# Seven products instead of full tiles for the output of the second MLP, in a phase per chunk, with the split of streamed weights shared by two engines

### What is the reference?

```python
def _moe_ref(x, w_in, w_out):            # 512 -> 2048 -> 512
    h = x @ w_in
    g = h * np.cos(h)
    return (g @ w_out).astype(np.float32)

def _moe2_ref(x, w_gate, w_val, w_out, rms_g):   # 512 -> 1536 -> 512
    rms = np.sqrt(np.mean(x * x, axis=-1, keepdims=True) + 1e-06)
    xn = x / rms * rms_g
    g = xn @ w_gate
    silu = g * (1.0 / (1.0 + np.exp(-g)))
    val = xn @ w_val
    return (silu * val @ w_out).astype(np.float32)

def reference(**kwargs):
    attn_out = _attn_ref(**attn_kwargs)
    x = attn_out.transpose(0, 2, 1, 3).reshape(B * S, H * D)
    x = _moe_ref(x=x, **moe_kwargs)
    return _moe2_ref(x=x, **moe2_kwargs)
```

### What was edited?

- The output of the second MLP is made transposed (512 by 2304; the host turns it), from seven products per pair of hidden blocks, like gate and value. A product `down2(c, d)` is six matmuls of 128x384; a chunk has 42 (7 kinds by 6 pairs). They no longer stand between the steps of the up part: two come in its last step, and 40 follow it as a phase of their own.
- The hidden values of a chunk are kept (`aa`). GpSimd makes their sums (`sum0`, `sum1`, `sum4`, `sum2`), ScalarE the high parts and VectorE the low parts, into a ring of six operands (`opd`).
- The weights of the down product are now streamed too: `wsplit` holds 18 groups of seven, not 12, and each is read once a chunk. Three weight sums per step of the first MLP are prepared instead of two, in six buffers instead of three; VectorE makes the low part of one in seven, GpSimd of the others.
- Gate and value products alternate between two PSUM banks each, and the first products of a step are issued ahead of the last ones of the step before.
- VectorE's loop over two chunks of the first MLP is written out.

```diff
@@ -41,7 +41,14 @@
 LASTC = NCH - 1
 RING = 16
 PREP = (0, 1, 5, 3, 2, 4, 6)
-NWP = NP * F2
+HALF2 = F2 // 2
+NF = F2 + HALF2
+NWP = NP * NF
+NDN = NP * HALF2
+NITEM = NP * F2 + NDN
+OPD = 6
+NWPB = 6
+DVE_LOW = (0,)
...
+    aa = at("aa", [P, 2, F2, CH], F32, slots_at + 20 * 4096)
+    opd = at("opd", [P, OPD, 2, CH], F32R, xs_at + 5 * CH * 4)
...
-    CA, CB = ps[:, 1, 0:CH], ps[:, 2, 0:CH]
-    Y2 = [ps[:, i, :] for i in (3, 7, 0, 4, 5, 6)]
+    CA, CB = ([ps[:, b, 0:CH] for b in banks] for banks in ((1, 0), (2, 3)))
+    DA, DB, DC = ps[:, 4:6, 0:CH], ps[:, 6:8, 0:CH], ps[:, 1:3, 0:CH]
     def turn_bank(c, t):
-        return ps[:, 2, :] if c else ps[:, (3, 7)[t % 2], :]
+        return ps[:, 7, :] if c else ps[:, (3, 7)[t % 2], :]
...
+    def up_at(c, f, o):
+        if o < 2:
+            return NITEM * c + (7 * f - 2 + 2 * o if f else o)
+        return NITEM * c + 7 * f + (o if o < 5 else 2 * o - 4)
+    def down_at(c, d):
+        return NITEM * c + NP * F2 + (2 * d - 2 if d < 2 else d)
...
+        def load_item(n, f, o):
             if n >= RING:
                 hold(sp, prod_done, n - RING + 1)
+            elif n == RING // 2:
+                for i in range(NWPB):
+                    hold(sp, wp_stored[i], 16 * NWP // NWPB)
+            sp.dma_start(wu[n % RING][:, :, :].bitcast(F32), wsplit[f, o]).then_inc(wu_in[n % RING], 16)
+        def load_up(c, f, o):
+            load_item(up_at(c, f, o), f, o)
+        def load_down(c, d):
+            o, q = divmod(d, HALF2)
+            load_item(down_at(c, d), F2 + q, o)
...
+        hold(sp, down_done, F1 * LASTC + 10)
+        for i in range(NWPB):
+            hold(sp, wp_stored[i], 16 * -(-2 * NP // NWPB))
+        for c in range(SC):
+            load_up(c, 0, 0)
+            load_up(c, 0, 1)
+            for f in range(F2):
+                for o in (2, 3, 4):
+                    load_up(c, f, o)
+                if f + 1 < F2:
+                    load_up(c, f + 1, 0)
+                else:
+                    load_down(c, 0)
+                load_up(c, f, 5)
+                if f + 1 < F2:
+                    load_up(c, f + 1, 1)
+                else:
+                    load_down(c, 1)
+                load_up(c, f, 6)
...
+            for d in range(2, NDN):
+                load_down(c, d)
...
         def weight_low(f, p):
             n = NP * f + p
-            w = wp[n % 3]
+            w = wp_of(n)
             hold(pool, wphi_ready, n + 1)
-            g.tensor_tensor(w[:, 1], wsrc(f, PREP[p]), w[:, 0].bitcast(F32), ALU.subtract).then_inc(wplo_ready, 1)
-            hold(pool, wplo_ready, n + 1)
...
+        def sum0(c, q):
+            hold(pool, opdlo_ready, NDN * c + q + 1)
+            hold(pool, b_done, F2 * c + 2 * q + 1)
+            g.tensor_tensor(a_quarter(0, 0, q), a_quarter(1, 0, q), a_quarter(0, 0, q), ALU.subtract).then_inc(sum0_ready, 1)
+            hold(pool, sum0_ready, HALF2 * c + q + 1)
+        def sum1(c, q):
+            d = 2 * HALF2 + q
+            hold(pool, prod_done, down_at(c, d - OPD) + 1)
+            hold(pool, b_done, F2 * c + 2 * q + 2)
+            g.tensor_tensor(opd_raw[:, d % OPD, 1, :], a_quarter(1, 1, q), a_quarter(0, 0, q), ALU.subtract).then_inc(sum1_ready, 1)
+        def sum4(c, q):
+            g.tensor_tensor(a_quarter(1, 0, q), a_quarter(1, 1, q), a_quarter(1, 0, q), ALU.subtract).then_inc(sum4_ready, 1)
+        def sum2(c, q):
+            hold(pool, opdlo_ready, NDN * c + HALF2 + q + 1)
+            g.tensor_tensor(a_quarter(0, 1, q), a_quarter(0, 1, q), a_quarter(1, 1, q), ALU.subtract).then_inc(sum2_ready, 1)
+            hold(pool, sum2_ready, 2 * (HALF2 * c + q) + 1)
+            g.tensor_tensor(a_quarter(0, 1, q), a_quarter(0, 1, q), a_quarter(0, 0, q), ALU.add).then_inc(sum2_ready, 1)
+        for f in range(NF):
             for p in range(NP):
                 if p < 4:
                     gate_sum(f, p)
-                weight_low(f, p)
-            if f == 5:
+                if PREP[p] not in DVE_LOW:
+                    weight_low(f, p)
+            if f == 7:
                 scale_y(ACH)
-            elif f == 9:
+            elif f == 14:
                 scale_y(ACH + 1)
...
+        for c in range(SC):
+            for q in range(HALF2):
+                sum0(c, q)
+            for q in range(HALF2):
+                sum1(c, q)
+            if c < SC - 1:
+                operand_low(c + 1, 1)
+            for q in range(HALF2):
+                sum4(c, q)
+            if c < SC - 1:
+                operand_low(c + 1, 3)
+            for q in range(HALF2):
+                sum2(c, q)
+            if c < SC - 1:
+                operand_low(c + 1, 5)
...
+            if n >= NWPB:
+                act.wait_ge(wp_stored[n % NWPB], 16 * (n // NWPB))
+            if n % NWPB >= 3:
+                act.wait_ge(xlo_ready, KT * prep_chunk(n) + KT)
...
-            first = NWP if not isinstance(c, int) else 2 * F1 * (c - ACH) - 4
+            first = NWP if not isinstance(c, int) else 3 * (F1 * (c - ACH) - 2)
...
-                for n in range(first + 2 * f, first + 2 * f + 2):
+                for n in range(first + 3 * f, first + 3 * f + 3):
...
+        def inner_high(c, d):
+            o, q = divmod(d, HALF2)
+            if d >= OPD:
+                act.wait_ge(prod_done, down_at(c, d - OPD) + 1)
+            elif c:
+                act.wait_ge(prod_done, down_at(c - 1, NDN - OPD + d) + 1)
+            done = HALF2 * c + q + 1
+            if o == 0:
+                act.wait_ge(a_done, F2 * c + 2 * q + 1)
+                src = a_quarter(0, 0, q)
+            elif o == 1:
+                act.wait_ge(a_done, F2 * c + 2 * q + 2)
+                src = a_quarter(0, 1, q)
+            elif o == 2:
+                act.wait_ge(sum1_ready, done)
+                src = opd_raw[:, d % OPD, 1, :]
+            elif o == 3:
+                act.wait_ge(sum0_ready, done)
+                src = a_quarter(0, 0, q)
...
+            a.activation(opd[:, d % OPD, 0, :], src, ACT.Copy).then_inc(opdhi_ready, 1)
+        def down_snapshot(c, k):
+            act.wait_ge(prod_done, down_at(c, 2 * HALF2 * k + HALF2 - 1) + 1)
+            if c:
+                act.wait_ge((c11_stored, c12_stored, c21_stored)[k], 16 * c)
+            a.activation((oa, ob, va)[k][:, :, :], DA, ACT.Copy).then_inc(dsnap_ready, 1)
...
+                else:
+                    for n in range(3 * (F1 * (c - ACH) + f - 2), 3 * (F1 * (c - ACH) + f - 1)):
+                        if 0 <= n < NWP and PREP[n % NP] in DVE_LOW:
+                            weight_low(n)
...
+        def inner_low(c, d):
+            o, q = divmod(d, HALF2)
+            dve.wait_ge(opdhi_ready, NDN * c + d + 1)
+            lo = opd[:, d % OPD, 1, :]
+            half, odd = {0: (0, 0), 1: (0, 1), 3: (0, 0), 4: (1, 0), 5: (0, 1), 6: (1, 1)}.get(o, (0, 0))
+            src = opd_raw[:, d % OPD, 1, :] if o == 2 else a_quarter(half, odd, q)
+            v.tensor_tensor(lo, src, opd[:, d % OPD, 0, :].bitcast(F32), ALU.subtract).then_inc(opdlo_ready, 1)
+        def add_down(c, to, snapped, snap, bank, d, done):
+            dve.wait_ge(dsnap_ready, SC * c + snap + 1)
+            dve.wait_ge(prod_done, down_at(c, d) + 1)
+            v.tensor_tensor(to[:, :, :], snapped[:, :, :], bank, ALU.add).then_inc(done, 1)
...
+            for d in range(OPD, NDN):
+                inner_low(c, d)
+                if d == 3 * HALF2 - 1:
+                    add_down(c, oa, oa, 0, DB, 2 * HALF2 - 1, c11_done)
+                elif d == 6 * HALF2 - 1:
+                    if c:
+                        dve.wait_ge(c22_stored, 16 * c)
+                    add_down(c, vb2, va, 2, DB, 4 * HALF2 - 1, c22_done)
+                if c < SC - 1 and XO_AFTER.get(d - 2) in (0, 2, 4, 6):
+                    operand_low(c + 1, XO_AFTER[d - 2])
+            add_down(c, va, va, 2, DC, 6 * HALF2 - 1, c21_done)
+            add_down(c, ob, ob, 1, DB, NDN - 1, c12_done)
...
-        def down2(i, t):
...
+        def first_products(c, f, o):
+            i = F2 * c + f
+            if i == 0:
+                pe.wait_ge(g_done, F1 * LASTC + F1 - 2 + o + NH)
+            elif i == 1:
+                pe.wait_ge(g_done, F1 * NCH + NH)
+                pe.wait_ge(turned, PT6)
+            elif o == 0:
+                pe.wait_ge(a_done, i - 1)
+            else:
+                pe.wait_ge(gb_ready, i - 1)
+            if f == 0 and c:
+                pe.wait_ge(c21_done, c)
+            product(c, f, o, (CA, CB)[o][i % 2], True)
+        def down2(c, d):
+            o, q = divmod(d, HALF2)
+            n = down_at(c, d)
...
+            pe.wait_ge(wu_in[n % RING], 16 * (n // RING + 1))
+            pe.wait_ge(opdlo_ready, NDN * c + d + 1)
+            dst = (DA, DB, DA, DB, DA, DC, DB)[o]
+            w, x = wu[n % RING], opd[:, d % OPD]
+            for m in range(2):
+                cols = slice(m * P, m * P + P)
```

(226 more changed lines are left out.)

265 lines of the change are left out of this document (77 added, 188 removed).

### What did one profiled run look like?

How to read it: one execution, slowest core, us unless ns; L and a number is a source line. 1 busy time by engine, 2 the same in 40 slices (tenths; PEclk the granted TensorE clock), 3 DMA queues, 4 the chain that set the end, 5 groups by cost and what they waited for, 6 DMA issues and landing times.

```text
span 968.3 us, 17365 instructions
## 1 busy us (share of the span) xinstructions
PE 945.9 (98%) x6016; PEld 841.7 (87%) x6016; DVE 588.6 (61%) x1193; ACT 421.2 (44%) x945; POOL 311.8 (32%) x366
## 2 busy tenths in 40 slices
PE   7889999999999999999999999999999999999998
PEld 5678888888888899999999999899888999999997
DVE  6678877766877675665768444446644456543344
ACT  4445546545644553544544433335322234433232
POOL 5948864221422175476574131112100002000000
PEclk9999999999999999999999999999999999999999
DMA  9522111111122134345346665555575555575631
GB/s 311 204 97 95 58 53 54 54 54 54 53 63 68 44 132 149 131 178 195 129 156 227 239 186 153 152 159 160 150 217 148 149 162 161 154 231 160 163 98 66
DMA packets 66172, 132.36 MB, mean 137 GB/s; under 512 B 7088, under 2 KB 7216, under 8 KB 66096
## 3 DMA queue, kind: packets, MB, share of 16 engines
q1 hardware_dynamic: 66096, 131.33, 43.1%
HBM read 104.56 MB, written 26.74 MB: 136 GB/s over the span
## 4 chain that ended last, share of the span: by engine, by line
PE 89%; DVE 3%; POOL 3%; ACT 2%; issue 1%; DMA 0%; POOLq 0%; DVEq 0%; SPq 0%; ACTq 0%
PE ps L1269 28%; PE ps L1271 27%; PE ps L1270 27%; POOL W L519 2%; PE ps L1188 1%; PE ps L1205 1%; PE ps L1343 1%; PE ps L1246 1%; PE ps L1222 1%; PE ps L1238 1%; PE ps L1225 1%; ACT L626 1%; DVE xs L967 0%; POOL vg_more L493 0%; ACT probd L626 0%
## 5 line engine op out<-in xcount | busy, mean ns | idle before, releaser
L1269 PE MATMUL ps<-xo,wu 128*128 128x384 f32 x504 | 168.6, 334 | 1.5 <-DVE gate_a L1093 1.5
L1270 PE MATMUL ps<-xo,wu 128*128 128x384 f32 x504 | 169.8, 337 | 0.0
L1271 PE MATMUL ps<-xo,wu 128*128 128x384 f32 x504 | 169.3, 336 | 0.0
L1269 PE MATMUL ps<-xs,W 128*128 128x384 f32 x384 | 133.6, 348 | 1.3 <-DVE xs L967 1.3
L1271 PE MATMUL ps<-xs,W 128*128 128x384 f32 x384 | 129.7, 338 | 0.0
L1270 PE MATMUL ps<-xs,W 128*128 128x384 f32 x384 | 129.2, 336 | 0.0
L1269 PE MATMUL ps<-W,ring 128*128 128x512 f32 x288 | 116.3, 404 | 0.0
L1271 PE MATMUL ps<-W,ring 128*128 128x512 f32 x288 | 113.4, 394 | 0.0
L1270 PE MATMUL ps<-W,ring 128*128 128x512 f32 x288 | 113.1, 393 | 0.0
L1269 PEld LDWEIGHTS ps<-xo,wu 128*128 128x128 f32 x504 | 94.6, 188 | 8.3 <-DVE gate_a L1093 1.8
L1270 PEld LDWEIGHTS ps<-xo,wu 128*128 128x128 f32 x504 | 94.5, 188 | 6.7
(11 more groups left out here) (132 smaller groups left out, 1712.6 us busy)
## 6 DMA issues: line engine op xcount, KB each, us to landing
wu<-wsplit SPq DMA_DIRECT2D x252, 256.0 KB, 2.9
wsplit<-wp SPq DMA_DIRECT2D x84, 256.0 KB, 2.0
W_raw<-w SPq DMA_DIRECT2D x8, 1024.0 KB, 13.9
qk<-qk SPq DMA_DIRECT2D x14, 576.0 KB, 4.0
gv<-wgv SPq DMA_DIRECT2D x12, 512.0 KB, 3.6
vw<-vwin SPq DMA_DIRECT2D x14, 384.0 KB, 3.1
out<-XY SPq DMA_DIRECT2D x18, 256.0 KB, 3.6
vg<-vgrp SPq DMA_DIRECT2D x26, 144.0 KB
```

The lines of the kernel that those rows point to most:

```text
L1269: t_.matmul(dst, a_lo, b_hi, start=first, stop=False, skip_group_check=True)
L1270: t_.matmul(dst, a_hi, b_lo, start=False, stop=False, skip_group_check=True)
L1271: return t_.matmul(dst, a_hi, b_hi, start=False, stop=last, skip_group_check=True)
```

### How long did it take before?

| | before |
|---|---|
| median of 3 runs | 970.52 us |
| the profiled execution, its own time | 970.04 us |
| span of that execution | 968.3 us |
| TensorE busy | 945.9 us (98%) |
| VectorE busy | 588.6 us (61%) |
| ScalarE busy | 421.2 us (44%) |
| GpSimd busy | 311.8 us (32%) |
| chain that ended last, share of TensorE | 89% |
| streamed loads of weight sums, 256 KB each | 252 |
| stores of weight sums, 256 KB each | 84 |
| moved by DMA, mean | 132.36 MB, 137 GB/s |
| granted TensorE clock | 1.00 |

### What happened to the run time?

Change in run time: +1.1%.

The changed kernel takes 981.08 us (median of 4 runs, 980.76 to 981.26) against 970.61 us before on the same chip: the ratio is 1.0108, 95% interval 1.0091 to 1.0126. It is 1.1% slower, where the columns of TensorE had promised 19 us less. The profiled execution has a span of 979.5 us, beside 968.3 before.

The account below looks back on a forecast made before the run. The prediction took TensorE to bound the second MLP and summed 970.5 - 19.1 - 2 + 4.5 = 953.9 us. It forecast 953.5 us, range 946 to 962, with chance 0.93 of faster.

Parts of the forecast that it names:

- TensorE bounds the second MLP, and 756 narrow matmuls replace 648 wide ones, for 19.1 us less: Second MLP's down product: 648 wide matmuls at 150.1 us become 756 narrow ones at 131.0 us, taking 19.1 us off.
- GpSimd's chain of sums comes 1 to 3 us late in two chunks, 3 us in all: Down phase: GpSimd's 24 sums and two wide low parts in sequence finish late in the first two chunks; 3 us added.
- The preparation of three weight sums per step fits GpSimd, and costs 1.5 us: Weight preparation: near 3.5 us of GpSimd work per 4.2 us step, fitting narrowly beside scaling y; 1.5 us added.
- The strongest way to the other side: Weight split outruns GpSimd and ScalarE, cosines late, steps 4.7 instead of 4.2 us: about 976 us; chance of slower 0.05.
- The transfers cost nothing: Down product's weight streaming: about 250 GB/s needed against 177 before; the queue had carried 393, so nothing was counted.
- 2 us come back at the end: End of kernel: 3 us of TensorE's idle time regained, less 1 us for a wider last addition.

### Why was the prediction wrong?

The main cause of the measured outcome is that VectorE and GpSimd slow each other down when both read all their operands from SBUF. In the new down phases each low part of VectorE took 1.0 us in the mean instead of 0.55, TensorE waited for it, and the three phases took 150.8 us instead of 3 x 41.6 = 124.8. With only the second operand of the low parts moved to an idle PSUM bank (other values, the same work), the phases took 130.4 us and the kernel 960.0 us instead of 981.1. The second cause, in the first MLP, is the third weight sum per step: with two per step alone the kernel took 974.1 us. With both edits it took 953.8 us.

The Trainium skill has the rule for the main cause on the page "SBUF — State Buffer", section "Who interferes with whom": an instruction of VectorE with two inputs in SBUF contends with a GpSimd instruction that reads SBUF, and one with at most one SBUF input, outside VectorE's two-port modes, does not. The trace agrees: in the first down phase, low parts from two SBUF inputs ran to 2179 ns beside GpSimd's operations, those with a PSUM input stayed at 542 to 556 ns.

- **TensorE bounds the second MLP, and 756 narrow matmuls replace 648 wide ones, for 19.1 us less.** Right as arithmetic: the matmuls of the down phase follow each other at 0.173 us, and with the engines' conflict and the third weight sum both taken out the kernel took 953.8 us, 17 us less than the kernel before. Wrong as a bound: in the down phase TensorE was not what set the pace.
- **GpSimd's chain of sums comes 1 to 3 us late in two chunks, 3 us in all.** This is the step that failed. The sum priced GpSimd's chain at an estimated 1.0 us per sum as if it ran alone, and VectorE's low parts of the operands, 36 in a phase, stand in it nowhere. The chain by itself costs about what was said, 3 us forecast and some 4.5 us measured: 960.0 us with the operand in PSUM, and 955.5 us, in one run, with the operand in SBUF again and GpSimd's sums cut to 8 of 384 columns. What was left out is the engines' effect on each other. It made the sums up to 1.39 us and the low parts 1.0 us in the mean, and it cost the down phases 20.4 us (150.8 us to 130.4 with the operand in PSUM alone). A hint stood in the trace of the kernel before: in its second MLP the product of two SBUF tiles on VectorE took 607 and 620 ns in the mean in two of its three groups, the additions from PSUM 554, and the three groups of low parts of 128x768 took 952, 1205 and 1432 ns, though they do the same work.
- **The preparation of three weight sums per step fits GpSimd, and costs 1.5 us.** Mis-sized. It delayed the first product of the second MLP by 9.05 us. With two sums per step alone, that delay vanished (532.65 us) and the kernel took 974.1 us, so the term is 6.9 us of the kernel's time. The mean load was right: 3.5 of 4.2 us were forecast, and GpSimd was busy for 84.4 of the 100 us from 420 to 520 us. But the work comes in bursts, and ScalarE and VectorE stand in line for it in the middle of their own work for TensorE. Moving one scaling of y on GpSimd behind the preparation gave back 3.6 us. How the rest divides between GpSimd, ScalarE and the stores stays open, and so does the share of the engines' conflict: GpSimd's low parts of the weight sums held in `gvs` took 817 and 844 ns here and 783 ns in the kernel before. The strongest way to the other side that was named, ScalarE waiting for GpSimd and the cosines coming late, did occur, at this smaller size.
- **The transfers cost nothing.** Right: in the first two down phases they ran at 215 GB/s, and with GpSimd's sums cut to 8 columns at 269 GB/s, where the phases took 41.9, 41.8 and 41.6 us, TensorE's own pace.
- **2 us come back at the end.** Wrong: TensorE's 4.25 us of idle time in the last 68.3 us of the kernel before were nearly all the last copy and store. Its last matmul started 4.5 us before the end of the span; in the kernel after it is 4.35 us.
- **Not foreseen:** the first steps of the second MLP lose 2.7 us. TensorE waits for snapshots of ScalarE until 561.15 us (1.73 us idle) and 564.18 us (0.68 us). ScalarE does the sums of squares, and VectorE the copy of the last y, from 558.5 to 561.3 us. In the kernel before, the tiles of the down product stood between those products and may have given them time. The waits are read from the trace, and no run changed this order.

With both causes removed 953.8 us was measured, and 953.5 us had been forecast. That agreement is in good part luck. Even then the down phases took 131.6 us, 6.8 above TensorE's pace where 3 were forecast (this execution also had a stretch at the lower clock, 0.50 from 671.0 to 674.3 us), the first steps lost their unforeseen 2.7 us, and nothing came back at the end. Against that, TensorE's program lost pauses of the kernel before that the forecast did not count, near 5 us: 0.28 us ahead of each of twelve groups of transposes that stood behind a tile of the down product, and 1.47 us once, between two chunks. The kernel after has neither. The line of the longer one, from the kernel before:

```profile
682.52 0.44 PE L1269 MATMUL ps<-xo,wu 128*128 128x384 f32 x1 [1.47 <-DVE gate_a L1093]
```

### What carries over to other kernels?

Before work is put on GpSimd beside a VectorE that TensorE waits for, list which VectorE operations in that stretch read two SBUF tiles, and cost them at the length of a GpSimd operation, not at their own (here 1.35 us and more instead of 0.55). An operand in PSUM takes them out of the conflict: the run that shows it read idle data there, so a kernel that is to be right would have to put the high part itself into PSUM, which was not tried. A mean load of 84% is no slack for an engine whose results other engines need in strict order: look for its longest block of other work, and ask who stands behind it. And when fillers are taken from between dependent products into a phase of their own, look for the waits that they covered: 2.7 us here, by the trace alone.

### What did the runs show of the hardware that was not expected?

- The slow-down is mutual and of the order of a whole operation of the other engine. A low part of 0.55 us took up to 2179 ns, near the 2.13 us of one wide operation of GpSimd beside it; GpSimd's sums of 1017 ns in the up part became up to 1377 ns in the down phases. The Trainium skill says of such a pair, on the page "SBUF — State Buffer", section "Summary: rules for kernel authors", that the one that issues second is fully blocked until the first has finished. The trace agrees with that: eight low parts took 11.16 us, 1.4 us each, beside sums of 1.3 to 1.7 us and one wide operation of 2.13. Which of two operations got in first is not seen here.
- A stall can cost more than itself. In the second down phase of the kernel after, TensorE paused for 1.68 us before 808.26 us and again briefly before 809.54 us, and then the granted clock fell to the lower of its levels, 1.2 GHz, as the window from 809.80 to 813.20 us shows (clock 0.51):

```profile
809.80:813.20 3.40, 3.40 (x12) 3.40 (x12) 3.40 (x3) 0.83 (x2) 3.40 (x3) 0.51 0.46 134
```

  and the matmuls in it start 0.32 us apart instead of 0.173. Together they lost about 1.6 us. Pauses of the same length in the first down phase did not bring the clock down.
